# Attention scores in two passes of float32r operands that hold the bucket bits as rows, instead of three passes

### What is the reference?

```python
q_bits = (np.einsum('bhsd,dk->bhsk', q, proj) > 0).astype(np.int64)
k_bits = (np.einsum('bhsd,dk->bhsk', k, proj) > 0).astype(np.int64)
q_bucket = np.sum(q_bits * powers, axis=-1)
k_bucket = np.sum(k_bits * powers, axis=-1)
mask = q_bucket[:, :, :, None] == k_bucket[:, :, None, :]
scores = np.where(mask, scale * np.matmul(q, k.transpose(0, 1, 3, 2)), -1000000000.0)
attn = np.exp(scores - np.max(scores, axis=-1, keepdims=True))
attn = attn / (np.sum(attn, axis=-1, keepdims=True) + 1e-09)
x = np.matmul(attn, v)          # attention output of one head
...                             # top-1 mixture of 8 experts, then (x @ w_a * (x @ w_b)) @ w_out
```

### What was edited?

Q and K are each transposed once, four 128-column blocks at a time, into QB (rows 0 to 63 Q high, 64 to 127 Q low) and KB (rows 0 to 63 K low, 64 to 127 K high). A DMA copies Q's high part into the upper 64 rows of a second operand QA, and another copies K's high part into KA. The projections of Q and K are summed into one PSUM bank, 384 positions at a time, on different rows; one VectorE operation with a threshold and a factor for each row writes the bits of both into rows 64 to 127 of QA, and a DMA moves K's bit rows into KA. Scores are then QA against KA (bits and high by high) and QB against KB (high by low and low by high): the product of the two low parts now is left out, and the bits ride in the pass of the high parts. The logits' addition moves from VectorE to GpSimd. Diff, with lines taken away cut where the kernel above shows them:

```diff
@@ -68,31 +64,27 @@
-        ZH, ZL, ident_r = (FR[:, n * P:(n + 1) * P] for n in range(3))
+        ZQH, ZQL, ZKH, ZKL, ident_r = (FR[:, n * P:(n + 1) * P] for n in range(5))
-        QS = [take_fr(S) for _ in range(2)]
-        KS = [take_fr(S) for _ in range(2)]
-        KX = [take_fr(S) for _ in range(2)]
+        QA, KA, QB, KB = ([take_fr(S) for _ in range(2)] for _ in range(4))
-        K3 = [take_fr(NQ, 3, D) for _ in range(2)]
+        K2 = [take_fr(NQ, 2, D) for _ in range(2)]
...
@@ -437,11 +423,26 @@
             for c in range(EARLY):
                 load(c)
+            def move_rows(h, u):
+
+                need(sp, prepped, 4 * h + 3)
+                sp.dma_start(QA[u][0:D, :].bitcast(f32), QB[u][0:D, :].bitcast(f32)).then_inc(qk_ready[u], 16)
+                need(sp, prepped, 4 * h + 4)
+                sp.dma_start(KA[u][0:D, :].bitcast(f32), KB[u][D:P, :].bitcast(f32)).then_inc(qk_ready[u], 16)
+                for n in range(2):
+                    need(sp, bits_done, 2 * h + n + 1)
+                    sp.dma_start(KA[u][D:D + 32, n * HALF:(n + 1) * HALF].bitcast(f32),
+                                 QA[u][D + 32:P, n * HALF:(n + 1) * HALF].bitcast(f32)).then_inc(qk_ready[u], 16)
+
+            move_rows(0, 0)
             for u in range(2):
                 head(u, u)
+                move_rows(u + 1, 1 - u)
             with sp.Fori(1, NH // 2 - 1) as hp:
                 for u in range(2):
                     head(2 * hp + u, u)
+                    move_rows(2 * hp + u + 1, 1 - u)
+            move_rows(NH - 1, 1)
             for c in range(EARLY, NCE + 9):
                 load(c)
...
@@ -486,18 +487,26 @@
                         continue
                     pool.wait_ge(s[u], 16 * ((h >> 1) + 1))
-                    need(pool, prep_ps, NQ * (h - 1) - (NQ // 2 if raw is qraw else 0))
-                    hi = dst[u][:, :, 0, :] if raw is qraw else dst[u][:, :, 1, :]
+                    need(pool, prep_ps, 3 * (h - 2) + (2 if raw is qraw else 3))
+                    hi, lo = (dst[u][:, :, n, :] for n in ((0, 1) if raw is qraw else (1, 0)))
                     pool.tensor_tensor(hi, raw[u], one.unsqueeze(2).to_broadcast([P, NQ, D]), ALU.mult).then_inc(qk_hi, 1)
                     pool.wait_ge(qk_hi, n + 1)
-                    if raw is qraw:
-                        ins = pool.tensor_tensor(dst[u][:, :, 1, :], raw[u], hi.bitcast(f32), ALU.subtract)
-                    else:
-                        ins = pool.tensor_tensor(dst[u][:, :, 0:3:2, :], raw[u].unsqueeze(2).to_broadcast([P, NQ, 2, D]),
-                                                 hi.bitcast(f32).unsqueeze(2).to_broadcast([P, NQ, 2, D]), ALU.subtract)
-                    ins.then_inc(qk_split, 1)
+                    pool.tensor_tensor(lo, raw[u], hi.bitcast(f32), ALU.subtract).then_inc(qk_split, 1)
             split_qk(0, 0, True)
+
+            marks = 0
+            for to, bounds in ((worth, ((114, 1.0), (96, 0.0), (82, 2 * MISS), (76, -MISS), (70, -MISS))),
+                               (above, ((102, -1.0), (96, 0.0), (76, -1.0), (70, 0.0)))):
+                pool.memset(to, 0.0).then_inc(bit_rows, 1)
+                marks += 1
+                for p, value in bounds:
+                    pool.wait_ge(bit_rows, marks)
+                    pool.affine_select(out=to, in_=to, compare_op=ALU.is_ge, fill=value, base=-p,
+                                       pattern=[[0, 1]], channel_multiplier=1).then_inc(bit_rows, 1)
+                    marks += 1
+            pool.wait_ge(bit_rows, marks)
+
             pool.memset(RH, 0.0).then_inc(consts, 1)
             pool.wait_ge(consts, 4)
...
@@ -511,6 +520,13 @@
             def store_x(h, g):
                 need(pool, x_out, 2 * h + g + 1)
+                need(pool, lg_add, 2 * h + g)
+                if isinstance(h, int):
+                    b = h // H
+                    lg = LG[:, b * NQ + g * GT:b * NQ + (g + 1) * GT, :]
+                else:
+                    lg = LG[:, ds(((h >> 3) & (B - 1)) * NQ + g * GT, GT), :]
+                pool.tensor_tensor(lg, lg, XF[g][:, :, D:FW], ALU.add).then_inc(lg_add, 1)
                 if isinstance(h, int):
                     dst = x_v[:, h // H, g * GT:(g + 1) * GT, (h % H) * D:(h % H + 1) * D]
                 else:
...
@@ -586,23 +603,16 @@
         @block.scalar
         def _(act):
...
+            def copy_qk(h, u, n):
+
+                act.wait_ge(prep_ps, 3 * h + n + 1)
+                for src, dst, scale in (((PRB[:, 0:512], QB[u][:, 0:512], SCALE),),
+                                        ((PRB[:, 0:256], QB[u][:, 512:768], SCALE), (PRB[:, 256:512], KB[u][:, 0:256], 1.0)),
+                                        ((PRB[:, 0:512], KB[u][:, 256:768], 1.0),))[n]:
+                    act.activation(dst, src, ACT.Copy, scale=scale).then_inc(prepped, 1)
             def step(h, u, t):
                 tau = NQ * h + t
...
                 if within(tau - 2, 0, TAU_END):
                     _, _, tl = lagged(h, u, t)
                     g, c = tl // GT, tl % GT
...
@@ -620,14 +630,16 @@
                     need(act, probs_t, tau - 2)
                     act.activation(PR[te % 2].rearrange("p (b k) -> p b k", b=2), SP[te % 2][:, :, 0:HALF], ACT.Exp, bias=nbs[:, c:c + 1],
                                    scale=scl[:, c:c + 1], accum_out=rsum[:, c:c + 1]).then_inc(probs, 1)
+                if t < 3 and within(h + 1, 0, NH):
+                    copy_qk(h + 1, 1 - u, t)
                 n, hv, _, _, third = pv_of(h, u, t)
                 if third == GT - 1 and within(hv, 0, NH):
                     act.wait_ge(heads_t, n + 1)
                     need(act, fin, n)
                     act.activation(OTS, OT[:, 0:GW], ACT.Copy).then_inc(heads_ts, 1)
-            for rho in range(NQ + 1):
-                prep_copy(rho, (rho // NQ, rho // NQ, rho % NQ))
+            for n in range(3):
+                copy_qk(0, 0, n)
             all_steps(act, step)
...
@@ -751,51 +763,43 @@
         @block.vector
         def _(dve):
...
+            dve.memset(FR[:, 0:4 * P].bitcast(f32), 0.0).then_inc(setup, 1)
             dve.wait_ge(consts, 3)
             dve.tensor_copy(ident_r, ident).then_inc(setup, 1)
             dve.wait_ge(cst, 32)
...
+            dve.wait_ge(setup, 2)
+
+            def bit_columns(m, side):
+
+                if side == 0:
+                    return m[:, D:D + 4 * NBITS].rearrange("p (a b) -> p a b", a=2)[:, :, 0:NBITS]
+                return m[:, D + 32 + NBITS:D + 32 + 3 * NBITS].rearrange("p (a b) -> p a b", a=2)
+
+            both = PJ.unsqueeze(1).to_broadcast([P, 2, NBITS])
+            for side, m in enumerate((ZQH, ZKH)):
+                dve.tensor_copy(bit_columns(m, side), both).then_inc(setup, 1)
             dve.wait_ge(setup, 4)
...
+            for side, (m, high) in enumerate(((ZQL, ZQH), (ZKL, ZKH))):
+                dve.tensor_tensor(bit_columns(m, side), both, bit_columns(high, side).bitcast(f32), ALU.subtract).then_inc(setup, 1)
+            for u in range(2):
+                dve.memset(KA[u][D + 32:P, :].bitcast(f32), 0.0).then_inc(ka_zero, 1)
             dve.wait_ge(k_in[0], 16)
...
+            dve.tensor_copy(K2[0][:, :, 1, :], kraw[0]).then_inc(k0_split, 1)
             dve.wait_ge(k0_split, 1)
...
+            dve.tensor_tensor(K2[0][:, :, 0, :], kraw[0], K2[0][:, :, 1, :].bitcast(f32), ALU.subtract).then_inc(k0_split, 1)
             dve.memset(LG.rearrange("p a b -> p (a b)"), 0.0).then_inc(lg_zero, 1)
             dve.wait_ge(lg_zero, 1)
...
+            def bits_of(h, u, n):
+
+                dve.wait_ge(z_ps, 2 * h + n + 1)
+                dve.tensor_scalar(QA[u][D:P, n * HALF:(n + 1) * HALF], PRB[D:P, 0:HALF], above[D:P, :], worth[D:P, :],
+                                  ALU.is_gt, ALU.mult).then_inc(bits_done, 1)
             def step(h, u, t):
                 tau = NQ * h + t
...
                 if within(tau - 1, 0, TAU_END):
                     c = (u * NQ + t - 1) if t else (1 - u) * NQ + NQ - 1
...
@@ -803,6 +807,8 @@
                     dve.tensor_scalar(scl[:, c:c + 1], nmx[:, c:c + 1], MISS / 2, None, ALU.is_lt)
                     dve.scalar_tensor_tensor(out=nbs[:, c:c + 1], in0=nmx[:, c:c + 1], scalar=MISS / 2, in1=nmx[:, c:c + 1],
                                              op0=ALU.is_lt, op1=ALU.mult).then_inc(shifts, 1)
+                if t >= 4 and within(h + 1, 0, NH):
+                    bits_of(h + 1, 1 - u, t - 4)
                 if t in (2, 5) and within(h - 1, 0, NH):
                     g = t // 3
...
@@ -815,18 +821,10 @@
                     dve.wait_ge(fin, n + 1)
                     need(dve, x_st[g], 16 * (h - 1))
+                    need(dve, lg_add, n - 1)
                     o = OT[:, 0:GT * FW].rearrange("p (t c) -> p t c", t=GT)
                     rec = rrec[:, g * GT:(g + 1) * GT].unsqueeze(2)
```

(132 more changed lines are left out.)

### What did one profiled run look like?

The page is one execution under the profiler, slowest core; times in us unless marked ns, Lnnn a source line. Parts: engine busy times, 40 slices in busy tenths (PEclk is TensorE's granted clock), DMA queues, the critical chain, the costliest instruction groups (busy, mean ns, idle before and its releaser), DMA issues.

```text
span 874.0 us, 15000 instructions
## 1 busy us (share of the span) xinstructions
PE 820.4 (94%) x5318; PEld 738.6 (85%) x5318; DVE 533.5 (61%) x1004; ACT 429.3 (49%) x736; POOL 172.9 (20%) x181
## 2 busy tenths in 40 slices
PE   6899999999999998589999999699999999999995
PEld 5799999999999997489999999688888888888884
DVE  4788878878888888666666666443345343453311
ACT  2577676676676666245555555333234233333210
POOL 5453333444433315340000000000001000010001
PEclk9999999999999999789999999999999999999998
DMA  4202111111111201285665556323324423333001
GB/s 142 84 11 64 37 36 36 41 36 36 36 36 36 66 10 38 62 285 169 193 193 187 183 189 192 124 74 119 97 77 132 129 80 112 97 130 111 0 1 48
DMA packets 62199, 81.54 MB, mean 93 GB/s; under 512 B 5824, under 2 KB 46784, under 8 KB 62144
## 3 DMA queue, kind: packets, MB, share of 16 engines
q1 hardware_dynamic: 58688, 71.38, 25.7%
q0 software_dynamic: 3456, 9.44, 3.3%
HBM read 74.52 MB, written 6.29 MB: 92 GB/s over the span
## 4 chain that ended last, share of the span: by engine, by line
PE 82%; DVE 8%; issue 4%; ACT 3%; DVEq 1%; POOL 0%; ACTq 0%; DMA 0%; POOLq 0%; SPq 0%
PE PTP L1176 32%; PE SP L1176 20%; PE SP L1132 8%; PE PTP L1089 7%; PE SP L1072 6%; PE OT L1117 5%; PE OT L1102 2%; PE PRB L1061 2%; DVE AR L804 2%; DVE AR L841 2%; ACT AR L621 1%; DVE FR L860 1%; DVE FR L834 1%; ACT FR L640 1%; DVE AR L820 1%
## 5 line engine op out<-in xcount | busy, mean ns | idle before, releaser
L1176 PE MATMUL PTP<-FR 128*128 128x512 f32 (+1 forms) x1632 | 301.6, 338 | 10.5 <-DVE FR L860 10.5
L860 DVE TENSOR_TENSOR FR<-AR,FR 128x1024 fp32r<-128x1024 f32 (+3 forms) x195 | 180.6, 951 | 190.7 <-ACT FR L640 158.9
L1176 PEld LDWEIGHTS PTP<-FR 128*128 128x128 f32 x1632 | 256.1, 192 | 45.2 <-issue 10.0
L1176 PE MATMUL SP<-FR 128*128 128x224 f32 (+1 forms) x1200 | 200.2, 316 | 4.7 <-DVE AR L961 4.7
L1176 PEld LDWEIGHTS SP<-FR 128*128 128x128 f32 x1200 | 171.8, 190 | 22.6 <-DVE FR L860 5.7
L640 ACT ACTIVATE FR<-AR 128x1024 fp32r<-128x1024 f32 x114 | 118.1, 1051 | 1.8 <-DVE AR L828 1.8
L613 ACT ACTIVATE FR<-PTP 128x768 fp32r<-128x768 f32 x96 | 77.9, 812 | 76.0 <-PE PTP L1089 76.0
L834 DVE TENSOR_TENSOR FR<-PTP,FR 128x768 fp32r<-128x768 f32 x96 | 91.7, 955 | 35.7 <-ACT FR L613 35.6
L585 POOL DMA_INDIRECT out_dram<-AR x12 | 11.8, 985 | 472.8 <-DVE AR L1019 471.0
L1132 PE MATMUL SP<-FR 128*128 128x384 f32 x384 | 98.2, 378 | 0.0
L621 ACT ACTIVATE AR<-SP,AR 128x768 f32<-128x768 f32 x96 | 95.1, 990 | 4.3 <-DVE AR L804 4.1
(11 more groups left out here) (100 smaller groups left out, 689.4 us busy)
## 6 DMA issues: line engine op xcount, KB each, us to landing
AR<-in_moe_w_dram SPq DMA_DIRECT2D x64, 512.0 KB, 3.6
AR<-in_moe_w_a_dram SPq DMA_DIRECT2D x18, 512.0 KB, 3.6
AR<-in_moe_w_b_dram SPq DMA_DIRECT2D x18, 512.0 KB, 3.5
AR<-in_moe_w_out_dram SPq DMA_DIRECT2D x18, 512.0 KB, 4.4
AR<-in_q_dram SPq DMA_DIRECT2D x16, 192.0 KB, 2.6
AR<-in_k_dram SPq DMA_DIRECT2D x16, 192.0 KB, 2.7
AR<-in_v_dram SPq DMA_DIRECT2D x16, 192.0 KB, 2.4
x_rows<-AR POOLq DMA_DIRECT2D x32, 96.0 KB, 2.3
```

Of the source, the lines that this page charges most:

```text
L860: return dve.tensor_tensor(out, a, b, op)
L1176: ins = pe.matmul(ps, l, r, start=first and m == 0, stop=last and m == 2)
```

### How long did it take before?

| | before |
|---|---|
| time, median of 3 | 873.97 us (873.74 to 875.28) |
| profiled execution, its own time | 875.64 us |
| span of its trace | 874.0 us |
| TensorE busy | 820.4 us (94%) |
| VectorE busy | 533.5 us (61%) |
| ScalarE busy | 429.3 us (49%) |
| GpSimd busy | 172.9 us (20%) |
| 100 to 300 us (attention): TensorE / VectorE / ScalarE busy | 196.2 / 162.5 / 137.0 of 200 us |
| granted TensorE clock, 100 to 300 us | 1.00 |

### Faster or slower?

The edit hardly moved the run time (+0.22%).

The changed kernel takes 877.00 us (median; 874.77 to 878.75), the kernel before 874.37 us: a ratio of 1.0022, 95% interval 1.0012 to 1.0032. It is slower by about 2 us, some 0.2%, where 47 us less had been forecast.

The account below looks back on a forecast made before the run. The prediction took TensorE to bound the attention heads, with the loop of transposed probabilities about level after the change. It summed 874 − 51 (heads) + 4 (opening) = 827 us, between 813 and 843 us.

Parts of the forecast that it names:

- some 4 us per head off TensorE: In the attention heads: fewer score passes, projection passes and transposes take 4.1 us per head off TensorE, 65 us over 16 heads.
- the chain of waits stayed on it: In the attention heads before the change: TensorE is the bound and holds the waits, one head taking 20.67 us.
- a floor of about 2.73 us per step: Probabilities' transposes, one PSUM buffer: transposes, copy, subtraction and a semaphore's delay take about 2.73 us before the next step writes.
- I add 0.9 us per head: In each head: 0.9 us for uneven steps, the second projection waiting on the first half's bits, and the last bit rows.
- the 16.6 us that TensorE's own work was to take: In each head after the change: TensorE's remaining work is 16.6 us, 2.76 us per step.
- land in time at the head boundaries: Last bit rows: transfer lands about when the next head's first scores need it, 2.3 us against some 2.7 us other work.
- the opening pays 4 us: Before the first scores: constants and a transfer cost about 4 us, an estimate.
- the way to the other side: At every head boundary: bit rows late behind queued loads, over 3.5 us more idle than allowed, about 880 us; slower, chance 0.05.
- 17.5: In attention: a head takes 17.5 us after the change, 3.2 us less, 51 us in all.

### Why was the prediction wrong?

The main cause of the outcome is the order of work on VectorE, which the forecast did not follow: about 23 of the 50 us between the forecast (827 us) and the measured time (877.00 us). The change makes the next head's bits right after the previous step's row maximum and shift (the shift is a 128x1 operation that makes the exponential's bias), and lets TensorE's second projection wait for the first half of the bits, because both use one PSUM bank. As the maximum needs the finished scores, and the next scores stand behind the projection, the two steps hung together in one chain: maximum (0.97 us), shift (0.69), bits (0.70), and only then projection (0.97) and scores (0.71). TensorE did the step's transposes and product with V meanwhile and then stood still for 0.99 us. One step per head so took 4.07 us. In the next the second bits, the reciprocals and the scaling of the output stood, behind maximum and shift, between the scores and the product with V, and TensorE stood still for 1.00 us: 3.96 us. With the two bit operations placed ahead of the maximum, and nothing else changed, these steps took 2.97 and 3.42 us and the kernel 853.54 us, about 23 us less than with the change alone.

Point by point:

- That the change takes some 4 us per head off TensorE: right by the rows of the chain. A step's scores fell from 1.04 to 0.71 us, and the two long projections of a head take 0.71 us each where nothing holds them. TensorE's busy sum fell by less, 45.5 us or 2.8 us per head; that difference was not traced.
- That TensorE was the bound before, and that the chain of waits stayed on it: the first half holds, as it was busy 98.10 us of 100 in attention, the second does not. In the very head that the forecast measured, the chain of before was off TensorE for over 5 us:

```profile
202.44 0.42 DVE AR L820
...
203.21 0.28 DVE FR L834
...
204.08 0.95 DVE AR L841
...
205.41 0.87 DVE AR L804
...
207.27 0.20 ACT AR L621
...
207.59 0.66 PE SP L1072 x4
```

These are the scaling of a head's output, the subtraction, the maximum, the shift (0.87 us, with a wait in it), the end of the exponential, and the projection that had waited for it. TensorE had other work under most of that and stood idle for only 0.38 us, once per head. So in one stretch of each head a chain through VectorE already lay level with TensorE before the change, a sign that the order of work there would count.
- That the loop of transposes, copy and subtraction of the probabilities then sets a floor of about 2.73 us per step: right in kind. Steps that nothing else holds take 2.83 us; the work of the loop is 2.68 us as forecast, but the next transposes start 0.15 us behind it and not 0.05.
- "I add 0.9 us per head" to the 16.6 us that TensorE's own work was to take, for uneven steps, for the second projection's wait on the bits, and for the bit rows: this is the step that failed. A head takes 20.3 us, so 3.7 us stood where 0.9 had been put. The two steps that hold the bits alone cost 2.4 us over the 5.7 us that two loops of 2.83 us would take. The forecast named the wait but took it for a short one, and did not count what stands ahead of the bits in VectorE's order.
- A cost that was in the trace of before and left out of the sum: VectorE's shift, a 128x1 operation, waits while GpSimd runs (mean 0.38 us from 60 to 330 us, 0.14 when alone). Before the change it cost TensorE little, the 0.38 us per head just shown; in the new chain it cost more. With a form of the shift that reads one tensor, and nothing else changed, the kernel took 869.65 us, some 7 us less than with the change alone. The Trainium skill, page "SBUF — State Buffer", section "Who interferes with whom", states that a VectorE instruction with two SBUF inputs contends with a GpSimd instruction that reads SBUF, and that the ports the two share are an exclusive lock. The trace agrees: all 45 shifts of the changed kernel that took over 0.22 us in attention ended at most 0.08 us behind a GpSimd operation, and none of the one-input form waited.
- That the bit rows, moved by DMA, land in time at the head boundaries: right, they took 1.9 us and nothing waited for them in the middle of attention.
- That the opening pays 4 us: too little, it paid 6.8 us. The first scores came at 26.96 us and not at 17.39, for the most part because the first row moves stood in one queue behind four weight loads of 512 KB: they were issued 2.4 us later for it, and the bit rows landed after 7.2 us. With those loads issued behind the moves, the bit rows landed in 2.3 us, the first scores came at 19.53 us and the kernel took 869.33 us. The Trainium skill, page "DMA: Bandwidth & Descriptors", section "Queues, rings and completion order", states that each DMA engine consumes the descriptors of a ring in ring order; these two landing times agree. The forecast had this queue in mind only as the way to the other side, at every head boundary; it held once, at the start.

Gain and loss cancel almost exactly, by chance: heads won 6.8 us in all and the opening lost 6.8 us by the first transposes of probabilities, so attention ends at the same time as before. The two traces differ by 0.9 us, behind attention; the 2 us of the measured difference were not traced further. With these three mended together (bits earlier, one-read shift, loads behind the moves) the kernel took 843.26 us, 32 us less than the kernel before in the same runs. The missing 16 us to the forecast are 1.1 us per head (18.6 against 17.5): six loops of 2.83 us make 17.0 us where the forecast had 16.6, and uneven steps add 1.6 us where it had 0.9. The trace puts most of that in the two steps that take 3.6 and 3.42 us, the one with the transposes of Q's and K's last third and an output product, and the one in which the product with V still waits for VectorE. That was read from the trace only.

### What carries over to other kernels?

When work leaves the engine that sets the time, follow the next chain through the order of instructions on every other engine, not through their busy shares: an operation that waits for a step's last product, placed ahead of one that the next product needs, makes a serial chain of both. Price such a chain by adding all that stands between two results of the old bottleneck, waits for another engine included, and check whether the waiting operation could stand earlier. A small transfer on which the first work hangs belongs ahead of large ones in its queue.

### What did the runs show of the hardware?

A VectorE operation on 128x1 elements that reads two tensors took 0.15 us alone and up to 1.26 us while a GpSimd operation ran; the same arithmetic with a per-partition scalar as second factor took 0.20 us, never more than 0.207 us from 60 to 330 us, though 0.05 us longer than the undisturbed two-read form. The bits of 64x384 elements took 0.69 us, where the two operations before, on 32x256 and 64x256, both took 0.41 us.
